# Expert rounds: another placing of the radix search, the scatters and the output transposes

### What does this kernel compute?

```python
def _moe2_ref(x, w_gate, w1, w2):
    N, D = x.shape              # 2304, 512
    E = w_gate.shape[1]         # 8
    cap = N // E                # 288
    logits = x @ w_gate
    flat = logits.flatten()
    order = np.argsort(-flat)
    assigned = -np.ones(N, dtype=np.int64)
    counts = np.zeros(E, dtype=np.int64)
    for idx in order:
        tok, e = (int(idx) // E, int(idx) % E)
        if assigned[tok] >= 0 or counts[e] >= cap:
            continue
        assigned[tok] = e
        counts[e] += 1
        ...
    out = np.zeros((N, D), dtype=np.float32)
    for e in range(E):
        mask = assigned == e
        h = np.maximum(x[mask] @ w1[e], 0.0)     # w1[e]: 512 x 1024
        out[mask] = h @ w2[e]                    # w2[e]: 1024 x 512
    return out
```

### What does the change do?

The search is moved seven steps later: its digits stand at new steps and only two of them, not three, are done at the end of the round before. GpSimd issues the three scatters of the round before behind its fifth remainder of w2 and no longer ahead of the first, and waits for them behind the seventh. The first two output blocks are transposed together behind step 52, the third behind step 61, the last behind step 2 of the next round, and ScalarE's copies of them are reordered to match.

```diff
-        COUNT = [49, 55, 60, 3, 10, 18]
-        SUM = [51, 57, 62, 5, 12, 19]
+        COUNT = [56, 61, 2, 7, 13, 20]
+        SUM = [58, 63, 4, 9, 15, 21]
         COUNT_FIRST = [0, 0, 1, 6, 12, 19]
         SUM_FIRST = [0, 0, 2, 7, 14, 20]
         RANK, LIST = 28, 40
         TURN_X = [59, 59, 62, 62]
-        TURN_Y = [49, 55, 60]
-        TURN_LAST = 3
+        TURN_Y = [52, 52, 61]
+        TURN_LAST = 2
...
-                if s in TURN_Y:
-                    pe_turn_y(pe, r, TURN_Y.index(s))
+                for d in range(KC - 1):
+                    if s == TURN_Y[d]:
+                        pe_turn_y(pe, r, d)
...
             for d in range(KC):
                 act_yt(act, r, d)
-                if d > 0 and not (following and d == KC - 1):
-                    act_yo(act, r, d - 1)
+                if d == KC - 2:
+                    act_yo(act, r, 1)
                 if following:
                     for f in range(2 * d, 2 * d + 2):
                         act_w1(act, r + 1, f)
-                    if d == KC - 2:
-                        act_x(act, r + 1, 0)
-                        act_x(act, r + 1, 1)
-                        act_yo(act, r, d)
-                        act_x(act, r + 1, 2)
-                        act_x(act, r + 1, 3)
+                if d == 1:
+                    act_yo(act, r, 0)
+                if following and d == KC - 2:
+                    act_x(act, r + 1, 0)
+                    act_x(act, r + 1, 1)
+                    act_yo(act, r, d)
+                    act_x(act, r + 1, 2)
+                    act_x(act, r + 1, 3)
+                if not following and d == KC - 1:
+                    act_yo(act, r, d - 1)
...
         def pool_round(pool, r, first=False, following=True):
-            if not first:
-                scatter(pool, r - 1)
             for f in range(EFC):
                 pool.wait_ge(w2_hi, EFC * r + f + 1)
                 pool.tensor_tensor(w2s[1][:, f, :], ...).then_inc(w2_lo, 1)
-                if f == 4:
+                if f == 4 and not first:
+                    scatter(pool, r - 1)
+                if f == 6:
                     if not first:
                         pool.wait_ge(scattered, 16 * GT * r)
                         pool.sem_inc(yo_free, GT)
...
-SPLIT = 3
+SPLIT = 2
```

### What did one profiled run look like?

One profiled execution on the slowest core, in us unless ns is written; L12 is line 12 of the kernel. 1 busy time (PEld: TensorE's weight loads), 2 busy tenths in 40 slices (PEclk: granted clock), 3 DMA queues, 4 the chain that ended last, 5 costly groups with the idle time before them and its releaser, 6 DMA issues. The chain is left out here.

```text
span 914.4 us, 20994 instructions
## 1 busy us (share of the span) xinstructions
PE 829.1 (91%) x7568; PEld 754.8 (83%) x7568; DVE 594.9 (65%) x1572; ACT 351.7 (38%) x856; POOL 317.5 (35%) x323
## 2 busy tenths in 40 slices
PE   3776999999999999999999999952999999999995
PEld 2565888888888888888898999942999999999995
DVE  3786876885786778767555555547766767766620
ACT  1554333333343343333333323202444554454461
POOL 4444211220221122112000000013777787787791
PEclk9655999998999999999999999975999999999998
DMA  8775232132032132310110100003535435525510
GB/s 178 207 218 146 61 78 65 39 89 76 21 81 77 52 64 73 85 55 4 40 41 1 46 0 24 1 24 125 194 130 211 154 107 209 178 83 209 204 60 27
DMA packets 97310, 85.39 MB, mean 93 GB/s; under 512 B 64752, under 2 KB 68848, under 8 KB 97264
## 3 DMA queue, kind: packets, MB, share of 16 engines
q1 hardware_dynamic: 94192, 75.34, 28.1%
q0 software_dynamic: 3072, 9.44, 3.3%
HBM read 70.60 MB, written 14.16 MB: 93 GB/s over the span
## 5 line engine op out<-in xcount | busy, mean ns | idle before, releaser
L455 PE MATMUL PS<-xs,W 128*128 128x256 f32 x1728 | 238.3, 289 | 0.3 <-issue 0.3
L455 PEld LDWEIGHTS PS<-xs,W 128*128 128x128 f32 x1728 | 227.7, 195 | 11.4 <-issue 4.0
L455 PE MATMUL PS<-W,g 128*128 128x512 f32 x864 | 219.7, 393 | 0.0
L455 PEld LDWEIGHTS PS<-W,g 128*128 128x128 f32 x864 | 153.4, 188 | 26.1 <-issue 1.0
L545 ACT ACTIVATE a_sb<-PS,one 128x256 f32<-128x256 f32 x144 | 68.5, 476 | 252.7 <-PE PS L455 252.7
L568 DVE TENSOR_SCALAR scratch<-a_sb 128x256 f32<-128x256 f32 x144 | 54.3, 377 | 98.6 <-ACT a_sb L545 98.6
L376 POOL TENSOR_TENSOR P<-P,top 128x640 f32<-128x640 f32 x16 | 21.1, 1318 | 250.3 <-DVE top L335 250.3
L1257 POOL TENSOR_TENSOR w1s<-w1r,w1s 128x512 fp32r<-128x512 f32 x64 | 80.5, 1286 | 26.0 <-ACT w1s L1169 25.8
L1099 PE MATMUL PS<-exs,w1s 128*128 128x288 f32 x256 | 81.6, 319 | 2.8 <-DVE ehs L1222 2.8
L1273 POOL TENSOR_TENSOR w2s<-w2r,w2s 128x512 fp32r<-128x512 f32 x64 | 80.9, 1288 | 7.7 <-ACT w2s L1193 7.6
L1099 PE MATMUL PS<-ehs,w2s 128*128 128x288 f32 x256 | 80.5, 314 | 1.1 <-POOL w2s L1273 1.1
(11 more groups left out here) (166 smaller groups left out, 1386.8 us busy)
## 6 DMA issues: line engine op xcount, KB each, us to landing
w1r<-in_moe_w SPq DMA_DIRECT2D x16, 1024.0 KB, 6.0
w2r<-in_moe_w SPq DMA_DIRECT2D x16, 1024.0 KB, 6.7
qn<-in_q SPq DMA_DIRECT2D x32, 144.0 KB, 3.7
kn<-in_k SPq DMA_DIRECT2D x32, 144.0 KB, 3.8
vd<-in_v SPq DMA_DIRECT2D x16, 288.0 KB
xt<-xT SPq DMA_DIRECT2D x16, 288.0 KB, 2.2
y<-scratch SPq DMA_DIRECT2D x18, 256.0 KB, 2.1
vw<-in_v SPq DMA_DIRECT2D x68, 64.0 KB, 2.4
```

What stands on the lines that cost most here:

```text
L455: r = pe.matmul(psum, wsel(w[i]), xsel(x[j]), start=first and t == 0, stop=last and t == 2)
```

### How fast was the old version?

| | |
|---|---|
| time, median of 3 runs | 914.99 us (912.92 to 918.52) |
| profiled execution: its time | 916.16 us |
| profiled execution: its span | 914.4 us |
| TensorE busy | 829.1 us (91%) |
| VectorE busy | 594.9 us (65%) |
| ScalarE busy | 351.7 us (38%) |
| GpSimd busy | 317.5 us (35%) |
| mean granted clock of TensorE | 0.931 |

### What was predicted before the run?

TensorE was taken to set the pace, busy 32.97 of 33.5 us a round. Stalls of 1.1 us up to step 13, plus 1.9 at w2's end, less 0.55, gave 2.5 a round, 15 for six: 929 us, 916 to 938.

### Did it help?

The kernel now needs 5.1% more time.

The changed kernel takes 960.78 us (median, 958.79 to 965.78) where the one before takes 914.56 us: ratio 1.0511, 95% interval 1.0491 to 1.0532, 46.2 us slower. The forecast was 929 us, 916 to 938.

A forecast was written before the change was run, and what follows sets the result against it.

The forecast's parts named there:

- 1.9 us at the end of w2: Expert rounds, eighth w2 piece: three scatters taking 4.0 us stand in the way behind piece five, costing 1.9 us a round.
- the moved count and its stall: Step 20 of a round: the count moved there hides some 0.6 us of the scatters' delay, its stall 0.7.
- the stalls of the search: First half of a round: TensorE stalls about 0.5 us at step 2, 0.3 at 7, 0.3 at 13, 0.7 at 20.
- the old stall of 0.34 us before the rank: TensorE's existing stall before RANK: should roughly stay at 0.34 us.
- 0.55 us a round saved: Second half of a round: one count leaves it, taking 0.55 us off the round.
- the way that was to lead to 912 us: Strongest opposite case: search keeps up, waits are absorbed, old stall before RANK goes, giving 912 us; within 1% had 0.25.

### Why the forecast of 929 us was too low

The forecast was a kernel slower by 14 us; the kernel became slower by 46.2 us (914.56 to 960.78). The direction and the place were right, the size was not.

The main cause is a wait that the forecast did not price. The change issues the three scatters of the round before behind the fifth remainder of w2 and makes GpSimd wait for their landing behind the seventh, so the eighth remainder, which TensorE needs, stands behind a DMA. With this wait put one piece later, behind the eighth, and nothing else altered, the kernel took 934.1 us: 26.7 of the 46.2 us come from the wait being ahead of the last piece, directly and by the clock. TensorE's waits for w2 fell from 24.3 to 2.3 us, and the granted clock of the rounds rose from 0.95 to 1.00.

The step that failed is the term "1.9 us at the end of w2". It was worked out from the 4.0 us in which three scatters are issued, with the pieces lined up behind them; the landing was put at nothing, though the wait for it is in the lines changed. Measured, TensorE stands still there for 3.4 to 4.0 us in each of six rounds, and works another 3.4 to 5.1 us at 1.2 GHz, which costs, estimated from the spacing of its matmuls, 1.5 to 2.3 us more. The issuing itself, to which the forecast gave all of the term, costs little: with the wait moved, TensorE's waits for w2 were 0.2 us and less in each of these rounds, 2.3 us in the whole kernel, and with the scatters also put back in front the kernel took 929.8 us, so that issuing them late costs some 4 us by the medians.

Nor does the 1.9 follow from the forecast's own figures. The eighth piece at 796.7 us, less the 795.1 at which TensorE wants it, is 1.6 us, and it says itself that 1.3 us of that are hidden behind the moved count and its stall. It also put the scatters of before in a time in which ScalarE had not delivered the pieces of w2; when GpSimd began on them at 783.95 us, three were delivered.

The landing is late because of where the scatters now stand. Before, they were issued at 780.5 to 783.9 us, over 5 us ahead of the load of the next w1 (789.3), and landed in 2.7 us. After, the load starts at 816.1, between the second scatter and the third, and the last lands 6.8 us after its issue. With the load held back until they had landed, they landed in 2.7 us again and GpSimd's wait was gone; this shows it, in a run of one execution. Most of the delay lies ahead of the transfer itself: if the packets go in the order of issue, those of the last scatter move from 821 to 824 us and start over 4 us after its issue; before the change they moved from 784.5 to 785.3 and started 1.5 us after it. The Trainium skill says, in "DMA: Bandwidth & Descriptors", section "Issuing engines are not separate DMA queues", that transfers issued from different engines run on the same 16 DMA engines and interleave; the runs agree, and their price for it here is 4.1 us on a scatter.

The clock was a second omission. In the rounds before the change no wait of TensorE was longer than 0.7 us and the granted clock stood at 1.00; after it the clock falls to 0.50, 1.2 GHz, behind each standstill of 3.4 to 4.0 us and stays there for some us. The Trainium skill, "TensorE: Matmul & The Clock Gate", Part 1, has the clock either at full or at half rate; that is what the rows show, 1.00 or 0.50 outside the slices in which it changes.

The forecast for the stalls of the search was right in mechanism and nearly in size. It gave about 0.5, 0.3, 0.3 and 0.7 us at steps 2, 7, 13 and 20, because the table for the next count is ready some 2.1 us after a sum; measured in a middle round, 0.52, 0.42, 0.24 and 0.61, with the table ready 1.9 to 2.1 us after the sum. That the old stall of 0.34 us before the rank would stay was wrong, it went. But moving a count out of the second half, which the forecast booked as 0.55 us a round saved, also brings TensorE some 0.9 us sooner to the transposes of the next tokens, and the gather is not always there. With the scatters put back in front the kernel took 929.8 us, with 7.2 us of waits for the table and 4.5 us for the gather (0.9 and 0.2 before). Of the 4.5 us, 3.5 fell in two rounds in which the gather also landed 0.8 and 1.7 us later than before; what delayed it there is open, as no run moved the search and kept the loads at their old time. With the load of w1 held back, both loads ran into the gather and it landed in 5.8 in place of 3.3 us. That this kernel's 929.8 us is the forecast's number is chance: of the 15 us forecast, 11 were for the end of w2, which costs next to nothing there.

The transposes two at a time, of which the forecast said nothing, cost about 3 us alone (917.7 us, beside 914.8 for the kernel before): they no longer share their places with the counts.

The parts do not add up. GpSimd's part alone, put into the kernel before, costs 41.9 us (956.0 in one execution), the search with the transposes, the scatters left in front, 15.7 us (929.8), together 57.6; the whole change costs 46.2. In the whole change the waits for w2 are 24.3 us in place of 27.5: 2.2 us of that is the wait at an earlier piece, which TensorE, held up by the search, no longer meets. And the wait for the gather shrinks from 4.5 to 0.9 us: the gather lands no faster (median 4.3 us, and 4.2 with the scatters in front), but it is issued 2.4 to 2.9 us after the list in place of 3.6 to 3.8, and TensorE, at 1.2 GHz behind the standstill, comes to the transposes about 11 us after the list in place of 9.5. These two are 6.8 of the 11.4 us between the sum and the whole; where the rest lies is open.

Of the way that was to lead to 912 us, the search keeping up and the old stall before the rank going, only the last came about: the search kept up in no run that moved it, with 5.8 to 7.4 us of waits for the table in each.

### What carries over to other kernels?

When a DMA is moved, look for the instruction that waits for its landing and for what stands behind it in that engine's order, and price the landing among the transfers that will then be in flight, not by the median of before. A wait of a few us on TensorE is to be charged with the half clock behind it, here about half as much again. A rearrangement that frees one transfer from a load may only hand the load to the next: holding w1 back cured the scatters and spoiled the gather, and the kernel took 961.4 us in place of 960.8.

### What did the runs show of the hardware?

- Scatters of 96 rows land in 2.7 us with no load beside them, and the last of three in 6.8 us beside a load of 2 MB that moves some 400 GB/s. In the DMA view of single us, the queue of the scatters moves no packet from 820 to 821 us, and its last 64 between 821 and 824.
- The clock of TensorE also fell behind a wait of 1.64 us for the gather, but stood at 1.00 behind a wait of 1.81 us in the same kernel and behind two of 1.57 and 1.85 us in the one with GpSimd's wait moved, so that the length of the wait alone does not tell it. With the scatters in front, the two stretches behind the wait of 1.64 us (the last three columns are granted clock, DMA share and GB/s):

```profile
705.90:708.90 3.00, 2.98 (x35) 2.81 (x36) 0.97 (x3) 0.75 (x3) 2.22 (x2) 0.70 0.00 0
708.90:712.00 3.10, 3.10 (x21) 3.01 (x21) 1.40 (x5) 2.23 (x6) 0.00 (x0) 0.74 0.00 0
```

- Behind the long waits it does not fall alike either: half rate from the first matmul on after 3.85 us (825.29), and only some 1.6 us later after 3.63 us (784.35).
- Small matmuls between large ones, the eighteen of a count or three transposes, cost more than their own time: the large ones behind them come 0.08 to 0.09 us late at each place at which their stream is broken.
